# Other sizes for the pairs of token blocks in the second half of a fused attention and two-layer-pair kernel

### Which function is being tuned?

```python
def _moe_ref(x, w_in, w_out):            # 512 -> 2048 -> 512
    h = x @ w_in
    g = np.maximum(0.01 * h, h)
    return g @ w_out

def _moe2_ref(x, w1, w2, w3, w_out):     # 512 -> 1024 -> 1024 -> 512
    a = x @ w1
    b = x @ w2
    h = a * b @ w3
    return h @ w_out
```

### What was edited?

The sizes of the five pairs become 512, 512, 512, 384, 384 in place of 512, 448, 448, 448, 448 (sum 2304 in both). At the end of four groups, three row blocks are begun with `f` 0 to 2 in place of two. A pair of 384 has six row blocks, so VectorE makes the low parts of the next pair's operands that are left over in a loop of its own.

```diff
-    BLOCKS = [NT] + [448] * 4
+    BLOCKS = [NT] * 3 + [384] * 2
...
                             rows(half, 0, range(3))
                         block(n, 6)
                     rows(half, 1, range(3))
+                    rows(half, 2, range(3))
                     for i in range(c):
-                        rows(half, i, [3] if i < 2 else range(4))
+                        rows(half, i, [3] if i < 3 else range(4))
...
                         add_rows(half, i)
                         if i < 7 and pair + 1 < len(BLOCKS):
                             low_of_y(pair + 1, i)
+                    if pair + 1 < len(BLOCKS):
+                        for i in range(len(row_blocks(BLOCKS[pair])), 7):
+                            low_of_y(pair + 1, i)
```

### What did one profiled run look like?

How to read it: one execution, slowest core, us unless ns; L and a number is a source line. 1 busy time by engine, 2 the same in 40 slices (tenths; PEclk the granted TensorE clock), 3 DMA queues, 4 the chain that set the end, 5 groups by cost and what they waited for, 6 DMA issues and landing times.

```text
span 1520.3 us, 20752 instructions
## 1 busy us (share of the span) xinstructions
PE 1501.5 (99%) x7564; PEld 1237.5 (81%) x7564; DVE 917.6 (60%) x1351; ACT 448.1 (29%) x816; POOL 275.8 (18%) x290
## 2 busy tenths in 40 slices
PE   7999999999999999999999999999999999999999
PEld 5677778787777787877788888888889888888987
DVE  6778888887878888878752233433533524525423
ACT  4322322322323323223232232322222323223221
POOL 6877145062310110200000010001002020020000
PEclk9999999999999999999999999999999999999999
DMA  8754344344332423332111021464375456547532
GB/s 245 221 149 132 101 146 130 103 139 146 95 107 62 130 74 106 111 102 61 40 36 56 0 84 49 162 237 171 137 295 200 178 217 236 214 146 277 221 125 101
DMA packets 101533, 210.57 MB, mean 139 GB/s; under 512 B 45152, under 2 KB 49248, under 8 KB 101472
## 3 DMA queue, kind: packets, MB, share of 16 engines
q1 hardware_dynamic: 93024, 176.18, 34.1%
q0 software_dynamic: 8448, 33.56, 6.4%
HBM read 161.48 MB, written 48.23 MB: 138 GB/s over the span
## 4 chain that ended last, share of the span: by engine, by line
PE 94%; DVE 3%; ACT 1%; issue 1%; DMA 0%; POOL 0%; SPq 0%; ACTq 0%; DVEq 0%
PE ps L606 52%; PE ps L759 23%; PE ps L780 13%; PE ps L662 2%; PE ps L634 2%; ACT fr L862 1%; PE ps L621 1%; DVE att L1074 0%; DMA io<-in_moe_w_out 0%; PE ps L647 0%; DVE att L1089 0%; DVE att L1087 0%; PE ps L675 0%; DVE ps L1097 0%; DVE att L1125 0%
## 5 line engine op out<-in xcount | busy, mean ns | idle before, releaser
L606 PE MATMUL ps<-fr 128*128 128x512 f32 x3648 | 862.1, 393 | 3.6 <-POOL fr L403 1.7
L606 PEld LDWEIGHTS ps<-fr 128*128 128x128 f32 x3648 | 675.6, 188 | 160.7 <-issue 11.8
L759 PE MATMUL ps<-fr 128*128 128x448 f32 (+1 forms) x1680 | 353.3, 370 | 1.1 <-issue 1.0
L759 PEld LDWEIGHTS ps<-fr 128*128 128x128 f32 x1680 | 315.1, 188 | 36.7 <-issue 2.7
L780 PE MATMUL ps<-fr 128*128 128x512 f32 x864 | 199.4, 389 | 0.0
L780 PEld LDWEIGHTS ps<-fr 128*128 128x128 f32 x864 | 162.2, 188 | 33.2
L1156 DVE TENSOR_TENSOR g<-g,ps 128x512 f32<-128x512 f32 x144 | 98.5, 684 | 128.9 <-ACT g L862 127.5
L862 ACT ACTIVATE att<-ps 128x448 f32<-128x448 f32 (+3 forms) x222 | 98.9, 461 | 245.1 <-PE ps L759 132.7
L862 ACT ACTIVATE g<-ps 128x512 f32<-128x512 f32 x152 | 90.6, 596 | 270.3 <-PE ps L606 270.3
L1151 DVE TENSOR_TENSOR fr<-g,fr 128x512 fp32r<-128x512 f32 x144 | 108.9, 757 | 89.9 <-ACT fr L862 89.9
L862 ACT ACTIVATE fr<-g 128x512 fp32r<-128x512 f32 x144 | 90.9, 631 | 191.9 <-DVE g L1156 191.9
(11 more groups left out here) (71 smaller groups left out, 864.4 us busy)
## 6 DMA issues: line engine op xcount, KB each, us to landing
fr<-w_w_sums_scratch SPq DMA_DIRECT2D x80, 896.0 KB, 6.0
fr<-w_w_out_split_scratch SPq DMA_DIRECT2D x40, 512.0 KB, 8.4
w_w_sums_scratch<-fr POOLq DMA_DIRECT2D x16, 896.0 KB, 4.1
att<-in_k SPq DMA_DIRECT2D x32, 288.0 KB
att<-in_q SPq DMA_DIRECT2D x64, 144.0 KB, 3.8
att<-in_v SPq DMA_DIRECT2D x32, 288.0 KB
y_scratch<-io SPq DMA_DIRECT2D x36, 256.0 KB, 2.3
io<-x_scratch SPq DMA_DIRECT2D x8, 1024.0 KB, 5.3
```

Source lines behind the costliest of these rows:

```text
L606: last = pe.matmul(dst, s_, m_, start=start and j == 0 and e == 0, stop=stop and j == len(terms) - 1 and e == 2)
L759: done = pe.matmul(dst, st, mv, start=i < 3 and j == 0 and e == 0, stop=j == 1 and e == 2, skip_group_check=True)
```

### How long did it take before?

| | before |
|---|---|
| median of 3 runs | 1521.61 us (1521.32 to 1521.63) |
| the profiled execution's own time | 1522.0 us |
| its span in the profile | 1520.3 us |
| TensorE matmuls busy | 1501.5 us, 99% of the span |
| TensorE weight loads busy | 1237.5 us, 81% |
| VectorE, ScalarE, GpSimd busy | 60%, 29%, 18% |
| granted TensorE clock, in tenths of full speed | 9 (90% or more) in all 40 slices |
| chain of work that ended last | TensorE 94% of the span |

### What was expected?

The prediction took TensorE, its matmuls back to back, as the bound. Block matmul time stayed even (353.2 us before, 353.1 after) and 2 us of queue waiting was added to 1521.6 us, giving 1523.5 us, range 1519 to 1538.

### Did it help?

New time over old: 1.0043, so close to no change.

| | before | after |
|---|---|---|
| median | 1521.61 us | 1528.99 us (1525.53 to 1530.17, 7 runs) |
| ratio after to before | | 1.0043, 95% interval 1.0034 to 1.0053 |
| the profiled execution's own time, its span | 1522.0, 1520.3 us | 1529.85, 1528.1 us |
| matmuls busy | 1501.5 us | 1502.3 us |
| block products (L759), idle time before them | 1.1 us | 8.0 us |

The account below looks back on a forecast made before the run.

Parts of the forecast that it names:

- The queue: In each of four halves, the next ring load queues behind 3.9 MB of transfers; 0.5 us of waiting each, 2 us.
- the weight load as a floor: Strongest way to a clearer loss: weight loads hold 384-column matmuls at 205 ns, 672 x 24 ns, giving 1538 us.
- The matmuls: Block matmuls on a line through 448 and 512 columns: 181.3 ns at 384, 353.2 us before, 353.1 after, nothing won.
- The way to a faster kernel: Cost beyond the columns shrinks by 6 ns in each of 672 384-column matmuls: 4 us, about 1517.5 us.
- The third row block begun early: Three row blocks begun early cover no wait, as row-block matmuls have no idle time, so they bring nothing.

### Why was the prediction right about the direction and the mechanism, and low in size?

The prediction was 1523.5 us, slower than the 1521.6 of before, with a range of 1519 to 1538; the kernel took 1529.0 us.

**The main cause, which was shown.** In each half (four groups of block products), the second of the two ring loads that bring the fourth group's weights lies behind the four loads of the combined matrix in the transfers. In the halves of 384 columns it lands 6.9 to 7.0 us after its own issue, but TensorE has only 5.0 us of work from that issue until it needs the load. Counted from the first issue ahead of it, after the half's first group, it is 14.2 us against 12.3. So TensorE stands for 1.9 us in each of four halves, of which the profile shows 7.2 us in all as idle time, and it goes on within 0.1 us of the landing. With 448 columns it has 5.9 us of work, and the load landed after 5.5 to 6.2. With the new sizes and the matrix asked for one group later, the load landed after 4.4 to 4.5 us, these waits were gone and the kernel took 1519.5 us. On the same chip the kernel before took 1522.0, and the new sizes with the matrix in its old place (and two row blocks begun early in place of three) took 1528.6. With the old sizes and 0.5 MB more behind the matrix, waits of 0.86 to 1.79 us appeared at the same matmul, and the kernel took 1532.8 us. The Trainium skill says, in "DMA: Bandwidth & Descriptors", section "Queues, rings and completion order", that a DMA engine takes the descriptors of one ring in their order; by that rule a small urgent load waits for whatever was asked for before it on the same queue, and the trace agrees, with 6.9 us to the landing behind the matrix and 4.5 us ahead of it.

**The queue: right in mechanism, its term too small.** The prediction said that the next ring load queues behind 3.9 MB and "allowed" 0.5 us in each of four halves, 2 us. It had worked out the 9.6 us of these bytes and the 7.6 us of a group, but neither the time to the start of the transfers and to the landing, nor where the load is first needed: not at the start of the fourth group, but one product earlier, since the order of work draws each group's first product ahead of the last product of the group before. From the first issue to the landing it was 14.2 us against 12.3 available, 1.9 us a half, and the term of 2 us came out at 8.2 us (with the start again after each stop, the clock left out). This is the step that failed. (A group has seven products and not the four that the prediction names; its 42 matmuls are right.) That the measured time lies in the range is in part luck: the queue term reached 1523.5 us, and the range went up to 1538 for the weight load as a floor, which the runs refute.

**What follows a wait: missing.** Behind one of the four waits of the profiled run the granted clock fell to 0.63 and 0.52 for two stretches of 2 us, and 42 matmuls took 9.10 us in place of 7.52, 1.6 us. The quickest of the seven runs, 3.5 us below the median, is the only one with a mean clock of 1.000. The prediction counted only the idle time itself.

**The matmuls: thought even, in fact cheaper.** The prediction drew a line through the busy time of 512 and 448 columns to 181.3 ns for 384 and found nothing won. Pieces of 162 matmuls without a wait, from the two kernels with the matrix asked for later, give 227.7, 203.6 and 174.5 ns for 512, 448 and 384; the line through the first two would have given 179.5. So by these prices the new sizes save 3.4 us of matmul time. The way to a faster kernel that the prediction named, 6 ns less of other cost for a matmul of 384, was there with 5 ns, and lay hidden under the waits.

**The weight load as a floor: rightly refused.** A weight load lasts 188 ns in the profile before at either size, and a matmul of 384 columns came 174.5 ns after the last. So loads overlap each other, and the 188 ns are a latency. The Trainium skill, in "TensorE: Matmul & The Clock Gate", section "Back-to-back issue gap", gives columns / 2.4 + 2.5 ns as the gap of an isolated matmul at the full clock, and says that at many columns this counts too much for a stream of weight loads and matmuls. At 384 columns the formula would be 162.5 ns, an estimate; the trace has 174.5 in such a stream, more and not less, so the measurement decides, and there the cost beyond the columns is some 14 ns.

**The third row block begun early: rightly put at nothing.** With two instead of three, and the new sizes, the kernel took 1528.6 us, with the same four waits.

The sum, from a half's first matmul to its first row block, in the two profiles, and against the same stretch without a wait:

| term | us |
|---|---|
| matmuls by size, 672 of 384 and 1008 of 512 in place of 1344 of 448 and 336 of 512 | -3.4 |
| four halves of 384: 30.14, 31.72, 30.24 and 30.12 us, without a wait 28.10 | +9.8 (1.6 of it the clock) |
| five halves of 512 ahead of them: 0.96, 0.32, 0, 0.20 and 0.16 us beyond 36.72 | +1.6 |
| what the kernel before lost in its eight halves of 448 beyond 32.83 | -1.4 |
| sum | +6.6 |
| second half in the profiles, from its second four groups: 1528.1 - 1031.87 against 1520.3 - 1030.83 | +6.8 |

The other 1.0 us between the two spans (7.8 us) lies ahead of this stretch (1031.87 against 1030.83), where the work of the first half is the same. The small losses in halves of 512 are the same wait: in four of the five, TensorE's weight loads stop ahead of the 121st matmul for 0.29 to 1.10 us and go on within 0.1 us of the landing of the same load, 6.6 to 7.4 us after its issue, where TensorE has 6.6 us of work. In the fifth the load landed after 6.3 us, in the one such half of the kernel before after 5.8, without a stop; why these differ is open. What the sizes bring without any wait was only worked out from pieces, since the kernel with the new sizes and the matrix asked for later still waits 2.3 us for the matrix itself.

### What carries over to other kernels?

When a change makes a stage of compute shorter, the transfers that were hidden behind it keep their length: take the time from issue to landing of the load that each stage needs first, with all that is asked for ahead of it, and compare it with the new time until that need, not with the mean share of the transfers, which was only 0.55 to 0.59 here in the 21 us ahead of each wait. A stage that runs without idle time may still have no margin, and a little more bytes in its queue show how much it has. What has long to go until it is needed is asked for behind what is needed next.

### What did the runs show of the hardware that was not expected?

A matmul of 448 columns is dearer than the line between its neighbours: 203.6 ns, where 227.7 at 512 and 174.5 at 384 give 201.1 halfway. Why is open.

An idle stretch of 1.79 us between two matmuls was followed, in one of four places, by a granted clock of 0.52 to 0.63 over 4 us, which cost almost as much as the wait itself (1.6 us). After three waits of the same length in the same run the clock stayed at 1.00. With the new sizes and two row blocks begun early in place of three it again fell behind one wait of four (0.60 over 4 us); with the old sizes and 0.5 MB more behind the matrix it fell behind none of eight waits of 0.86 to 1.79 us.
